# First stage of a convolution and two expert mixtures: gate products and first logits as packs of fp32 products on column tiles

## What was changed

The rows are no longer split in two fp32r parts for the first logits. Each chunk has three fp32 products, each with 32 columns of weights and each with 32 partitions of bank 7 of its own, and nothing is accumulated in PSUM; VectorE adds the part of the low channels after the transposes back (two operations in place of one reduction). The fold is made for four experts at a time, with the four experts' products next to each other, each in 32 partitions of its own. Both fold groups come at chunks 5 and 13 in place of eight single folds from chunk 1 to chunk 11, with two more buffers for the weights, and the loads and splits of the first expert's weights come earlier. The ring of row buffers goes from 8 to 10 chunks, GpSimd's pause after each scatter stays only for the first 6 of 15 chunks, the second mixture's ring goes from 8 to 12, and the first expert runs three slots in place of four before the second one.

```diff
-XIN, XROW = 4, 8
-FOLD_BEFORE_RANKS = {1: 0, 2: 1, 3: 2, 4: 3, 7: 4, 8: 5, 9: 6, 11: 7}
-TURNED_AFTER = {7: 2, 8: 3, 10: 4, 11: 5, 13: 6}
-FOLD_ACROSS_AT, FOLD_TURN_AT, FOLD_OUT_AT = {4: 0, 11: 1}, {5: 0, 12: 1}, {5: 0, 12: 1}
+XIN, XROW = 4, 10
+FOLD_BEFORE_RANKS = {5: 0, 13: 1}
+TURNED_AFTER = {5: (2,), 6: (3,), 13: (4, 5), 14: (6, 7)}
+FIRST_W1_AFTER, FIRST_W2_AFTER = 11, 12
+FOLD_ACROSS_AT, FOLD_TURN_AT, FOLD_OUT_AT = {5: 0, 13: 1}, {6: 0, 14: 1}, {6: 0, 14: 1}
-W1_HIGH_AT, W1_LOW_AT, W2_HIGH_AT = 10, 11, {14: (0, 1)}
+W1_HIGH_AT, W1_LOW_AT, W2_HIGH_AT = 8, 9, {11: (0,), 12: (1,)}
-RING = 8
+RING = 12
-EARLY_AT = list(range(4, CHUNKS - 1))
-DUE_COLUMNS = len(EARLY_AT) + 1
+EARLY_AT = list(range(4, CHUNKS - 2))
+DUE_COLUMNS = CHUNKS - EARLY_AT[0]
+PACED = 6
-FIRST_SLOTS = 4
+FIRST_SLOTS = 3
-LANES = 2 * 4 * E
-RANKS = CHUNK * 4 * E
+QUAD = 32
+LANES = 3 * QUAD
+RANKS = CHUNK // 2 * LANES
...
             def lanes_out(c):
                 act.wait_ge(even_done, c + 1)
                 act.wait_ge(logits_done, c)
-                nc.scalar.activation(xh_even[:], bank[4][:, 0:HALF], ACT.Copy).then_inc(even_ready, 1)
-                act.wait_ge(low_done, c + 1)
-                nc.scalar.activation(xh_low[:], bank[6][:, 0:HALF], ACT.Copy).then_inc(low_ready, 1)
+                nc.scalar.activation(x_even[:], bank[2][:, 0:HALF], ACT.Copy).then_inc(even_ready, 1)
                 act.wait_ge(odd_done, c + 1)
-                nc.scalar.activation(xh_odd[:], bank[5][:, 0:HALF], ACT.Copy).then_inc(odd_ready, 1)
+                nc.scalar.activation(x_odd[:], bank[5][:, 0:HALF], ACT.Copy).then_inc(odd_ready, 1)
...
-            def lanes_split(c):
+            def lanes_low(c):
                 dve.wait_ge(logits_done, c)
-                dve.wait_ge(even_ready, c + 1)
-                V.tensor_tensor(xl_even[:], bank[4][:, 0:HALF], xh_even[:], ALU.subtract).then_inc(even_split, 1)
-                dve.wait_ge(low_ready, c + 1)
-                V.tensor_tensor(xl_low[:], bank[6][:, 0:HALF], xh_low[:], ALU.subtract).then_inc(low_split, 1)
-                dve.wait_ge(odd_ready, c + 1)
-                V.tensor_tensor(xl_odd[:], bank[5][:, 0:HALF], xh_odd[:], ALU.subtract).then_inc(odd_split, 1)
+                dve.wait_ge(low_done, c + 1)
+                V.tensor_copy(x_low[:], bank[6][:, 0:HALF]).then_inc(low_ready, 1)
...
-                link(V.reduce_sum(c_lg[:], halves, AX.X))
+                link(V.tensor_copy(c_low[:].rearrange("p (i r) e -> p i r e", r=2), shared))
+                link(V.tensor_tensor(c_lg[:].rearrange("p (i r) e -> p i r e", r=2), own,
+                                     c_low[:].rearrange("p (i r) e -> p i r e", r=2), ALU.add))
...
             def first_logits(c):
                 pe.wait_ge(lt_ready, c)
-                logits = bank[7][0:LANES, 0:HALF]
                 pe.wait_ge(even_ready, c + 1)
-                T.matmul(logits, g1s[:, 0, :], xh_even[:], start=True, stop=False)
+                pe.wait_ge(odd_ready, c + 1)
                 pe.wait_ge(low_ready, c + 1)
-                T.matmul(logits, g1s[:, 2, :], xh_low[:], start=False, stop=False)
-                pe.wait_ge(odd_ready, c + 1)
-                T.matmul(logits, g1s[:, 1, :], xh_odd[:], start=False, stop=False)
-                pe.wait_ge(even_split, c + 1)
-                T.matmul(logits, g1s[:, 0, :], xl_even[:], start=False, stop=False)
-                pe.wait_ge(low_split, c + 1)
-                T.matmul(logits, g1s[:, 2, :], xl_low[:], start=False, stop=False)
-                pe.wait_ge(odd_split, c + 1)
-                T.matmul(logits, g1s[:, 1, :], xl_odd[:], start=False, stop=True).then_inc(logits_done, 1)
+                for k, (own, lanes) in enumerate(((0, x_even), (0, x_odd), (1, x_low))):
+                    last = T.matmul(bank[7][k * QUAD:(k + 1) * QUAD, 0:HALF], gate[:, own, :], lanes[:], start=True, stop=True)
+                last.then_inc(logits_done, 1)
...
-            def fold(e):
-
-                dst = bank[3][2 * GATES * (e % FOLD_FIRST):2 * GATES * (e % FOLD_FIRST + 1), :]
-                if e == 0:
+            def fold(group):
+
+                experts = range(group * FOLD_FIRST, (group + 1) * FOLD_FIRST)
+                if group == 0:
                     pe.wait_ge(fold_gates_in, 32)
-                pe.wait_ge(turned_loaded[e % 2], 16 * (e // 2) + 16)
-                if e >= FOLD_FIRST:
+                else:
                     pe.wait_ge(fold_out, 1)
-                turned = turned_of(e)
+                for e in experts:
+                    pe.wait_ge(turned_loaded[e % FOLD_FIRST], 16 * group + 16)
                 for k in range(3):
-                    last = T.matmul(dst, g2[:, k, :], turned[:, k * F // 2:(k + 1) * F // 2], start=(k == 0), stop=(k == 2))
+                    for e in experts:
+                        dst = bank[3][2 * GATES * (e % FOLD_FIRST):2 * GATES * (e % FOLD_FIRST + 1), :]
+                        last = T.matmul(dst, g2[:, k, :], turned_of(e)[:, k * F // 2:(k + 1) * F // 2], start=(k == 0), stop=(k == 2))
                 last.then_inc(folded, 1)
...
                     G.indirect_dma_start(rows_dram[0], bass.IndirectOffsetOnAxis(c_pos[:, c % XROW, t:t + 1], axis=0),
                                          x_row[:, c % XROW, t, :], None).then_inc(scattered1[c % XROW], 16)
-                    link(G.memset(pause[:], 0.0))
+                    if c < PACED:
+                        link(G.memset(pause[:], 0.0))
```

More of the change, by code:

```diff
@@ L132, in attention_and_two_mixtures @@
         band = sb("band", [P, HEADS, TILE])
-        g1_in = sb("g1_in", [P, 3, LANES])
-        g1s = sb("g1s", [P, 3, LANES], f32r)
+        gate = sb("gate", [P, 2, QUAD])
         g2 = sb("g2", [P, 3, 2 * GATES])
@@ L142, in attention_and_two_mixtures @@
         x_row = sb("x_row", [TILE, XROW, CHUNK, ROW])
-        xh_even, xh_odd, xh_low = [sb(f"xh_{k}", [P, HALF], f32r) for k in ("even", "odd", "low")]
-        xl_even, xl_odd, xl_low = [sb(f"xl_{k}", [P, HALF], f32r) for k in ("even", "odd", "low")]
+        x_even, x_odd, x_low = [sb(f"x_{k}", [P, HALF]) for k in ("even", "odd", "low")]
         lt = sb("lt", [LANES, HALF])
@@ L148, in attention_and_two_mixtures @@
         c_sh = sb("c_sh", [TILE, CHUNK, E])
-        c_lg = sb("c_lg", [TILE, CHUNK, E])
+        c_lg, c_low = sb("c_lg", [TILE, CHUNK, E]), sb("c_low", [TILE, CHUNK, E])
         c_val = sb("c_val", [TILE, CHUNK, E])
@@ L181, in attention_and_two_mixtures @@
         raw2 = sb("raw2", [P, F // P, D])
+        turned_2, turned_3 = [sb(f"turned_{i}", [P, 3 * F // 2]) for i in (2, 3)]
         w1mh, w1ml = sb("w1mh", [P, F], f32r), sb("w1ml", [P, F], f32r)
@@ L221, in attention_and_two_mixtures @@
         gates_in, fold_gates_in = sem("gates_in"), sem("fold_gates_in")
-        turned_loaded = [sem(f"turned_loaded_{k}") for k in ("even", "odd")]
+        turned_loaded = [sem(f"turned_loaded_{k}") for k in range(FOLD_FIRST)]
         setup_pool, setup_dve = sem("setup_pool"), sem("setup_dve")
@@ L232, in attention_and_two_mixtures @@
         even_ready, low_ready, odd_ready = sem("even_ready"), sem("low_ready"), sem("odd_ready")
-        even_split, low_split, odd_split = sem("even_split"), sem("low_split"), sem("odd_split")
-        gate_high, gate_ready = sem("gate_high"), sem("gate_ready")
         pair_ready = sem("pair_ready")
@@ L275, in turned_of, with last_chunk_of @@
         def turned_of(e):
-            return raw1[:].rearrange("p k f -> p (k f)")[:, 0:3 * F // 2] if e in (1, 3, 5) else raw2[:].rearrange("p c d -> p (c d)")
+            if e >= FOLD_FIRST + 2:
+                return x_in[:, last_chunk_of(e) % XIN].rearrange("p t d -> p (t d)")
+            return (raw2[:].rearrange("p c d -> p (c d)"), raw1[:].rearrange("p k f -> p (k f)")[:, 0:3 * F // 2],
+                    turned_2[:], turned_3[:], turned_2[:], turned_3[:])[e]
+        def last_chunk_of(e):
+            return CHUNKS - XIN + e - FOLD_FIRST - 2
         @block.sync
@@ L300, in load_turned @@
             def load_turned(e):
-                if e > 1:
-                    sp_.wait_ge(folded, e if e == E - 1 else e - 1)
-                sp_.dma_start(turned_of(e), w2_1_turned[e]).then_inc(turned_loaded[e % 2], 16)
+                if e >= FOLD_FIRST + 2:
+                    sp_.wait_ge(conv_done[1], last_chunk_of(e) + 1)
+                elif e >= FOLD_FIRST:
+                    sp_.wait_ge(folded, 1)
+                sp_.dma_start(turned_of(e), w2_1_turned[e]).then_inc(turned_loaded[e % FOLD_FIRST], 16)
             def load_chunk(c):
@@ L312, in _ @@
             load_chunk(0)
-            sp_.dma_start(g1_in[:].rearrange("p k e -> p (k e)"), gate1).then_inc(gates_in, 16)
+            sp_.dma_start(gate[:].rearrange("p k e -> p (k e)"), gate1).then_inc(gates_in, 16)
             load_chunk(1)
@@ L329, in _ @@
                 load_chunk(c)
[L330 to L336, removed]
+                if c == FIRST_W1_AFTER:
```

(76 more changed lines are left out.)

## What the kernel has to compute

```python
w = softmax(weight)                                   # 8 x 7
x = einsum('hk,bskhg->bshg', w, windows(x))           # 14336 x 192, fp32
# mixture 1
logits = x @ w_gate; e = argmax(logits); g = softmax(logits)[e]
x = g * (relu(x @ w1[e]) @ w2[e])                     # D=192, F=1024, E=8
# mixture 2
noisy = x @ w_gate2 + log1p(exp(x @ w_noise)) * noise
top2 = two largest of noisy; p = softmax(noisy[top2])
out = sum_k p[k] * (relu(x @ w1b[top2[k]]) @ w2b[top2[k]])
```

## Where the time went without the edit

| what | value |
|---|---|
| median of 3 runs | 1912.54 us (1910.51 to 1913.47) |
| the profiled execution, time and span | 1911.67 us, span 1909.7 us |
| TensorE matmul busy | 1867.5 us, 98% |
| VectorE busy | 1250.3 us, 65% |
| ScalarE busy | 932.8 us, 49% |
| GpSimd busy | 970.1 us, 51% |
| DMA | 187.34 MB, mean 98 GB/s |
| chain that ended last, share of TensorE | 85% |
| granted TensorE clock, mean | 0.993 |

### Profiler output for the unedited kernel

The page is one execution under the profiler, slowest core; times in us unless marked ns, Lnnn a source line. Parts: engine busy times, 40 slices in busy tenths (PEclk is TensorE's granted clock), DMA queues, the critical chain, the costliest instruction groups (busy, mean ns, idle before and its releaser), DMA issues.

```text
span 1909.7 us, 51788 instructions
## 1 busy us (share of the span) xinstructions
PE 1867.5 (98%) x14089; PEld 1820.7 (95%) x14090; DVE 1250.3 (65%) x4149; ACT 932.8 (49%) x2557; POOL 970.1 (51%) x1471
## 2 busy tenths in 40 slices
PE   9978999999999999799999999999999999999998
PEld 6658999999999999799999999999999999999998
DVE  5777787877877778555655655655655656556555
ACT  5555465555555546344444544544444445445444
POOL 4888655554444444444444444444444444444444
PEclk9989999999999999899999999999999999999999
DMA  8735442424324233322312322322322322322211
GB/s 285 229 111 152 127 135 91 134 86 122 121 75 123 85 118 118 109 64 64 97 61 63 100 62 64 106 62 68 99 64 68 96 64 69 98 64 81 83 61 48
DMA packets 114051, 187.34 MB, mean 98 GB/s; under 512 B 21723, under 2 KB 88275, under 8 KB 111719
## 3 DMA queue, kind: packets, MB, share of 16 engines
q1 hardware_dynamic: 73943, 106.58, 18.7%
q0 software_dynamic: 39936, 79.95, 12.7%
q10 hardware_dynamic: 144, 0.49, 0.1%
HBM read 113.18 MB, written 77.88 MB: 100 GB/s over the span
## 4 chain that ended last, share of the span: by engine, by line
PE 85%; DVE 6%; issue 4%; POOL 3%; DVEq 1%; DMA 0%; ACT 0%; POOLq 0%; ACTq 0%; SPq 0%
PE bank L1222 24%; PE bank L1227 14%; PE bank L1201 8%; PE bank L1202 8%; PE bank L1204 8%; PE bank L1203 8%; PE bank L1205 8%; POOL rows_of_mixture L1321 2%; PE bank L1190 2%; PE bank L1064 2%; DVE h_l L903 1%; PE bank L1140 1%; PE bank L1191 1%; DVE w1ll L700 0%; PE bank L1127 0%
## 5 line engine op out<-in xcount | busy, mean ns | idle before, releaser
L1222 PE MATMUL bank<-w2hl,h_h 128*128 128x384 f32 (+1 forms) x2832 | 653.4, 352 | 3.5 <-DVE w2hl L705 2.2
L595 ACT ACTIVATE h_h<-bank 128x512 fp32r<-128x512 f32 x708 | 423.2, 598 | 284.8 <-PE bank L1205 278.4
L903 DVE SCALAR_TENSOR_TENSOR h_l<-bank,h_h 128x512 fp32r<-128x512 f32 x708 | 476.9, 688 | 117.1 <-ACT h_h L595 85.0
L1222 PEld LDWEIGHTS bank<-w2hl,h_h 128*128 128x128 f32 x2832 | 468.2, 189 | 5.6 <-issue 3.5
L1227 PEld LDWEIGHTS bank<-w2hl,h_l 128*128 128x128 f32 x2832 | 417.5, 190 | 1.8 <-DVE h_l L903 0.3
L1227 PE MATMUL bank<-w2hl,h_l 128*128 128x192 f32 (+1 forms) x2832 | 416.6, 269 | 0.0
L1201 PE MATMUL bank<-x_h,w1mh 128*128 128x256 f32 x1416 | 403.8, 285 | 5.4 <-DVE x_h L867 5.4
L1202 PE MATMUL bank<-x_l,w1mh 128*128 128x256 f32 x1416 | 402.1, 284 | 0.0
L1203 PE MATMUL bank<-x_h,w1ml 128*128 128x256 f32 x1416 | 400.4, 283 | 0.0
L1204 PE MATMUL bank<-x_h,w1lh 128*128 128x256 f32 x1416 | 400.2, 283 | 0.0
L1205 PE MATMUL bank<-x_h,w1ll 128*128 128x256 f32 x1416 | 397.4, 281 | 0.0
(11 more groups left out here) (207 smaller groups left out, 2023.5 us busy)
## 6 DMA issues: line engine op xcount, KB each, us to landing
rows<-rows_of_mixture SPq DMA_DIRECT2D x179, 208.0 KB, 2.7
raw<-in_w_of_both SPq DMA_DIRECT2D x18, 1024.0 KB, 5.6
raw<-in_w_of_both SPq DMA_DIRECT2D x18, 768.0 KB, 5.1
out<-zeros SPq DMA_DIRECT2D x61, 192.0 KB
x_in<-in_x SPq DMA_DIRECT2D x15, 768.0 KB, 5.5
raw<-in_moe_w_turned SPq DMA_DIRECT2D x8, 768.0 KB, 6.0
rows_of_mixture<-pad_rows SPq DMA_DIRECT2D x22, 208.0 KB, 2.1
rows_of_mixture<-x_in,pos POOLq DMA_INDIRECT x248
```

The lines of the kernel that those rows point to most:

```text
L595: nc.scalar.activation(h_h[:, 2 * p:2 * p + 2, :].rearrange("p c t -> p (c t)"), bank[1 + p][:], ACT.Relu).then_inc(hh_ready[m], 1)
L903: V.scalar_tensor_tensor(h_l[:, 2 * p:2 * p + 2, :].rearrange("p c t -> p (c t)"), bank[1 + p][:], 0.0, h_h[:, 2 * p:2 * p + 2, :].rearran ...
L1222: T.matmul(dst, h_h[:, c, tok], both, start=(c == 0), stop=False)
```

## Measured

Faster: a run takes 0.84% less time than it did.

| | before | after |
|---|---|---|
| median | 1912.48 us (1910.51 to 1913.47) | 1896.22 us (1894.91 to 1897.47) |
| ratio, 95% interval | | 0.9916 [0.9899, 0.9933] |
| span of the profiled execution | 1909.7 us | 1894.0 us |

The launch is 16.3 us faster, 0.84%. The forecast was 22 us faster, 1890.5 us; the measured time lies inside its range.

What follows compares the result with a forecast made beforehand. The prediction took TensorE's order to set the first stage's pace: 16 (folds) + 5 (logits) + 2 (VectorE) + 1 (tail), less 2 for crowded loads, is 22 us, giving 1890.5 us, range 1881 to 1905.

Steps and rivals of the forecast that it cites:

- Column tiles overlap: First-stage folds on TensorE: four experts cost what one does, two groups of 2.7 us, so 16 us leave the path.
- Logits and VectorE: First-stage chunks: three overlapping fp32 products save some 5 us in 15 chunks; VectorE no longer holds TensorE back, about 2 us.
- The tail behind the last logits: Small steps behind the first stage stay; earlier splits of weights may save a microsecond or two, counted as 1 us.
- GpSimd's way, put at nothing: First-stage scatters: 1.5 us with pause, about 1.1 without; trailing TensorE costs no time by itself, though earlier slots could otherwise wait.
- Loads before the second fold: First stage: loads now crowded before the second fold take 2 us off the gain.
- The mixtures keep their time: The mixtures behind the first stage keep their time, so no gain or loss there.
- The way to the other side: First stage: fp32 column tiles don't overlap, folds stay 21.5 us, logits take 2.5 us, launch 1926 us; chance of slower 0.09.

## Looking back

### Why the prediction was right in kind, and what it mis-sized

**The cause of the measured gain.** Two ways through the first stage were shortened together, and the launch follows the later one. TensorE's way to the first slot became 23.6 us shorter (136.01 to 112.41 us), mainly because fp32 products in different column tiles (groups of 32 output partitions) run at the same time. GpSimd's way, the scatters that put all rows in DRAM, became 16.6 us shorter (last mark from 212.72 to 196.13 us), because it no longer pauses from the seventh chunk on. TensorE's part alone (the changed kernel with all pauses) gives a ratio to the kernel before of 0.9977, 4.4 us; GpSimd's part alone (the kernel before with fewer pauses) 0.9979, 4.0 us; both together 0.9916, 16.3 us. The spans of the traced executions say the same more sharply: 2.6 us, nothing, and 15.7 us. With no pauses at all the ratio is 0.9865. The longer rings, the order of the first slots and the earlier loads of weights were not tried by themselves.

**Column tiles overlap: right.** I forecast that four experts' fold products cost what one expert's did. Measured: 2 x 2.71 us in place of 8 x 2.69, 16.1 us off TensorE's way, as forecast. Kept apart by a short full-width product, a group takes 12.94 us, and the first slot comes 19.1 us later, some 4 us of it for the separators themselves. The Trainium skill, "TensorE: Matmul & The Clock Gate", section "Why this matters for your kernels", states that matmuls whose outputs lie in different groups of 32 PSUM partitions run concurrently, with 2.38 times the speed for three of 512 columns. The trace agrees that they overlap: three fp32 products of 480 columns took 0.93 us, where three of 512 in a row took 2.69 before; scaled to 480 columns that is 2.52 us, so 2.7 times.

**Logits and VectorE, forecast 5 + 2 us: 5.0 together.** From the second chunk's logits to the last chunk's, the kernel before took 127.85 - 25.72 = 102.1 us, the changed one 107.31 - 26.27 = 81.0. Less the fold's 16.1, 5.0 us are left. The pack by itself saves 1.30 - 0.93 = 0.37 us a chunk, inside the forecast. The step that was too high is that VectorE would no longer hold TensorE back. It still does: in ten of the 15 chunks the pack waits 0.16 us for VectorE's copy of the low part. The cycle of logits, transposes back, choice, low part and next logits sets the pace, 5.90 us a chunk. TensorE has hardly any slack in it either: in the kernel before, a chunk with neither a fold nor a wait took 5.91 us (100.12 to 106.03), one with a wait 6.4, and most with a fold 8.73, so 6.04 beside the fold (the 9.3 us that the forecast went by was one of the two longest). Keeping the three products apart put 2.0 us on every chunk. How the 5.0 us divide between the two terms, no run shows.

**The tail behind the last logits, forecast 1 us: 3.1.** From the last chunk's logits to the first slot it took 8.16 us before (127.85 to 136.01) and 5.10 after (107.31 to 112.41). TensorE's waits in it fell from 5.4 us (1.47, 3.44 and 0.50) to 2.8 (0.72 and 2.11). The forecast gave the earlier splits of weights as the reason; that was not tried by itself.

**GpSimd's way, put at nothing: minus 5.7.** This is the term that failed. The prediction saw that earlier slots might wait for landed chunks, and held that fewer pauses would prevent it, at about 1.1 us a scatter. The scatters are 1.30 us apart without a pause (0.99 of work and 0.30 that the trace calls issue), 1.52 with it. The third slot's rows were loaded at 138.39 us, behind the ninth landed chunk at 136.89, and TensorE stood for 5.05 us; behind the wait the granted clock was 0.50 between 141 and 145 us, and the slot took 11.9 us in place of 10.0. At 1.1 us the 24 scatters between the sixth mark (105.14 us) and the ninth would have taken 26.4 us in place of 31.8, an estimate, and the ninth mark would have come at about 131.5 us, close to the 130.95 at which the kernel without pauses loads these rows; so the size of one scatter made the difference. Without any pause the ninth chunk landed at 126.03 us, the wait was gone and the lead at slot 9 was 23.7 us instead of 18.2. And 5.3 us more on TensorE's way, by another order of the fold's products, cost nothing: a wait shorter by 3.8 us and a full clock behind it took them in.

**Loads before the second fold, forecast minus 2 us: none.** The second group started at 104.25 us with no idle time before it and took 2.71 us too.

**The mixtures keep their time: off by 2.5 us.** The lead falls from 18.2 us at slot 9 to 15.7 at the end. 1.7 us go at slot 66, in the second mixture's first expert, where layer 2 waited 2.8 us for sums that in turn waited for the rows fetched from DRAM (1.1 us before); in the kernel without pauses 4.3 us go there. The rest goes mostly in steps of about 0.1 us at the changes of experts (9.78 us before, 9.89 after). Why is open; no run looked at it.

The sum for TensorE's way to the first slot: 16.1 + 5.0 + 3.1, less 0.5 us by which the second chunk's logits come later, is 23.6 us, where the forecast's terms give 22. For the launch: 23.6 - 5.7 + 0.3 - 2.5 = 15.7 us, the difference of the two spans. That the first stage came so near the forecast is in part luck: 2 us too many for the logits and VectorE are made up by 2 us too few for the tail and by 2 us taken off for loads that cost nothing. The way to the other side, packs that don't overlap, did not come true; its price for the logits, 2.5 us for three products, is 2.96 with the separators.

### What to carry to other kernels

Fp32 products with 32 or fewer columns of weights are worth placing next to each other in different groups of 32 output partitions: here three or four of them cost about what one does. Before you add up what a shorter stage of one engine saves, write down when each other engine's hand-over (here the ninth and the last landed chunk) comes and when the shortened engine will ask for it: the lead ends at the first one that comes later. And read a long stretch of one engine in the chain of waits with care: taking 0.22 us from each of 72 scatters alone gave at most 4 us here, and with the other way shortened too it decided over about 12 (ratio 0.9977 with all pauses, 0.9916 with fewer).

### What the runs showed of the hardware that was not expected

- Column tiles overlap even when products of one tile stand in a row in the program: expert after expert, three products each, a group took 5.35 us, with one to three tiles at work at a time, not the 9.4 that I had worked out for overlap at the borders alone. A product of the third expert started at 57.20 us, before one of the second expert at 58.06 that stands ahead of it in the program.
- A product of 128 columns of weights and 8 of rows between two packed ones ended all overlap here, and cost more than the 0.11 us from its start to the next product: 1.09 us a product with its separator, where fp32 products in a row took 2.69 / 3 = 0.90.
- A scatter of 120 rows holds GpSimd for 0.99 us and the next starts 0.30 later, with or without a pause between; the pause adds 0.22.
- A wait of 5.05 us of TensorE cost 1.9 us more behind it, at half the granted clock (0.50 between 141 and 145 us, so 1.2 of 2.4 GHz). The idle time ahead of it and not the load on DMA goes with the low clock: with a wait of 1.21 us at the same place the clock was 1.00 between 143 and 147 us, at a DMA share of 0.90 against 0.91, and the slot took 10.1 us.
